# Expert weights split ahead of a group's eviction, the dense output evicted tile by tile, and the first rows' high parts made by ScalarE

### Which function is being tuned?

```python
# 1. attn_out = gated linear attention (a recurrence over S=768), reshaped to x (3072, 384)
# 2. mixture of experts, 8 experts, each row goes to one:
for e in range(E):                       # w1 (8, 384, 1024), w2 (8, 1024, 384)
    h = np.maximum(x[mask] @ w1[e], 0.0)
    out[mask] = gate_w[mask, None] * (h @ w2[e])
# 3. dense gated layer on the 3072 rows: w_gate, w_val (384, 1536), w_out (1536, 384)
g = x @ w_gate
silu = g * (1.0 / (1.0 + np.exp(-g)))
return (silu * (x @ w_val) @ w_out)
```

### What was edited?

`expert_high(w + AHEAD)` is issued ahead of `y_out` in a group's first step. In the dense stage the last `dn` of a group signals each of its three tiles, ScalarE evicts each by itself, GpSimd scatters each as it is copied, and the next group's first `dn` waits for its tiles one by one. The high parts of the first group's rows are made by ScalarE instead of VectorE, and ahead of ScalarE's first two dense loads. `up` takes its three products in another order, and waits for the low part of the rows only ahead of the third. The last waits for the stored output stand in SyncE's queue instead of GpSimd's.

```diff
+        UP_PRODUCTS = ((1, 0), (0, 0), (0, 1))
+        def down_done(eng, w):
+            g, f = divmod(w, FFC)
+            if f == FFC - 1:
+                eng.wait_ge(s_ot, TG * (g + 1))
+            else:
+                eng.wait_ge(s_o, w - g + 1)
...
             for g in range(NG):
-                pool.wait_ge(s_ob, g + 1)
                 for i in range(TG):
                     t = g * TG + i
+                    pool.wait_ge(s_ob, t + 1)
                     pool.indirect_dma_start(
                         out[:, :], bass.IndirectOffsetOnAxis(sorted_id[:, t:t + 1], 0),
                         osb[:, g % 2, i, :], None).then_inc(s_out[g % 2], 16)
-            for i in range(2):
-                pool.wait_ge(s_out[i], 16 * TG * (NG // 2))
...
             for g in range(1, NG):
                 load_group_yT(g)
+            for i in range(2):
+                sp.wait_ge(s_out[i], 16 * TG * (NG // 2))
...
-                nc.vector.tensor_copy(high, psum[:, x_bank(t, k), 0:GE]).then_inc(s_xh, 1)
+                if t > 0:
+                    nc.vector.tensor_copy(high, psum[:, x_bank(t, k), 0:GE]).then_inc(s_xh, 1)
...
                     if w >= 2:
-                        dve.wait_ge(s_o, w - 1)
+                        down_done(dve, w - 2)
...
                 for w in first_steps(t):
                     relu(w)
+                    if prepared_ahead(w):
+                        expert_high(w + AHEAD)
                     if w % FC == 0 and 0 < t < NG:
                         y_out(t - 1)
-                    if prepared_ahead(w):
-                        expert_high(w + AHEAD)
...
+            for k in range(KC):
+                act_e.wait_ge(s_xTp, k + 1)
+                nc.scalar.activation(x_p[:, 0, 0, k], psum[:, x_bank(0, k), 0:GE], ACT.Copy).then_inc(s_xh, 1)
             for j in range(2):
                 dense_load(j)
...
-                act_e.wait_ge(s_o, (g + 1) * FFC)
                 if g == 0:
                     act_e.wait_ge(s_yall, 1)
                 if g >= 2:
                     act_e.wait_ge(s_out[g % 2], 16 * TG * (g // 2))
-                nc.scalar.activation(osb[:, g % 2, :, :], psum[:, 4:7, 0:DM], ACT.Copy).then_inc(s_ob, 1)
+                for i in range(TG):
+                    act_e.wait_ge(s_ot, g * TG + i + 1)
+                    nc.scalar.activation(osb[:, g % 2, i, :], psum[:, 4 + i, 0:DM], ACT.Copy).then_inc(s_ob, 1)
...
                     if f == 0:
-                        pe.wait_ge(s_xT, KC * t + k + 1)
-                    for n, (i, j) in enumerate(PRODUCTS):
+                        pe.wait_ge(s_xh, KC * t + k + 1)
+                    for n, (i, j) in enumerate(UP_PRODUCTS):
+                        if f == 0 and j == 1:
+                            pe.wait_ge(s_xT, KC * t + k + 1)
...
-                if f == 0 and g > 0:
-                    pe.wait_ge(s_ob, g)
                 for i in range(TG):
+                    if f == 0 and g > 0:
+                        pe.wait_ge(s_ob, (g - 1) * TG + i + 1)
...
-                last.then_inc(s_o, 1)
+                    if f == FFC - 1:
+                        last.then_inc(s_ot, 1)
+                    elif i == TG - 1:
+                        last.then_inc(s_o, 1)
```

More of the change, by code:

```diff
@@ L338, in build @@
         s_o = sem("group_out_in_psum")
-        s_ob = sem("group_out_copied")
+        s_ot = sem("tile_out_in_psum")
+        s_ob = sem("tile_out_copied")
         s_out = [sem(f"group{i}_stored") for i in range(2)]
```

### Where does the old version spend its time?

The page is one execution under the profiler, slowest core; times in us unless marked ns, Lnnn a source line. Parts: engine busy times, 40 slices in busy tenths (PEclk is TensorE's granted clock), DMA queues, the critical chain, the costliest instruction groups (busy, mean ns, idle before and its releaser), DMA issues.

```text
span 1014.8 us, 15470 instructions
## 1 busy us (share of the span) xinstructions
PE 930.0 (92%) x5986; PEld 883.4 (87%) x5986; DVE 561.4 (55%) x963; ACT 370.8 (37%) x517; POOL 178.7 (18%) x207
## 2 busy tenths in 40 slices
PE   1587999999958999999999999999999999999994
PEld 0476888788848999999998999999999999999994
DVE  6977767765455665566644544454454444445432
ACT  7976788856443444444441011111101110010110
POOL 6233333432843221100000010010101010010101
PEclk9797999999968999999999999999999999999998
DMA  9997661630258987766421010000001010000000
GB/s 171 159 154 115 76 127 18 93 59 1 102 174 288 298 271 219 233 203 204 134 80 51 1 47 1 24 24 24 25 1 47 1 39 8 25 24 1 25 1 23
DMA packets 201782, 90.57 MB, mean 89 GB/s; under 512 B 150479, under 2 KB 196831, under 8 KB 201700
## 3 DMA queue, kind: packets, MB, share of 16 engines
q1 hardware_dynamic: 188772, 62.92, 27.9%
q0 software_dynamic: 4288, 14.18, 4.1%
q10 hardware_dynamic: 8640, 12.39, 3.7%
HBM read 69.72 MB, written 19.72 MB: 88 GB/s over the span
## 4 chain that ended last, share of the span: by engine, by line
PE 79%; ACT 5%; DVE 5%; issue 4%; DMA 2%; SPq 2%; POOL 1%; ACTq 0%; DVEq 0%; POOLq 0%
PE psum L1831 27%; PE psum L1843 15%; PE psum L1782 9%; PE psum L1795 9%; PE psum L1630 4%; PE psum L1639 4%; PE psum L1620 2%; PE psum L1675 2%; PE psum L1656 2%; PE psum L1609 2%; PE psum L1678 2%; PE psum L1611 1%; SPq L621 1%; ACT group_work L1539 1%; ACT L1294 1%
## 5 line engine op out<-in xcount | busy, mean ns | idle before, releaser
L1831 PE MATMUL psum<-xT_parts,w_parts 128*128 128x384 f32 x1728 | 318.5, 337 | 1.5 <-DVE xT_parts L1266 1.5
L1831 PEld LDWEIGHTS psum<-xT_parts,w_parts 128*128 128x128 f32 x1728 | 303.9, 188 | 1.8 <-issue 1.8
L1275 DVE TENSOR_TENSOR group_work<-group_work,psum 128x384 f32<-128x384 f32 x96 | 53.3, 555 | 239.3 <-ACT group_work L1588 239.2
L1588 ACT ACTIVATE group_work<-psum 128x384 f32<-128x384 f32 x96 | 47.2, 491 | 364.2 <-PE psum L1831 359.5
L1843 PE MATMUL psum<-w_parts,act_parts 128*128 128x384 f32 x864 | 168.0, 338 | 6.0 <-DVE act_parts L1283 6.0
L1843 PEld LDWEIGHTS psum<-w_parts,act_parts 128*128 128x128 f32 x864 | 152.4, 188 | 8.9 <-DVE act_parts L1283 8.9
L1782 PE MATMUL psum<-xT_parts,expert_parts 128*128 128x400 f32 x576 | 119.6, 353 | 4.0 <-DVE expert_parts L1218 3.5
L603 POOL DMA_INDIRECT out<-group_work,sorted_id x24 | 23.5, 979 | 547.4 <-ACT group_work L1594 542.5
L1795 PE MATMUL psum<-act_parts,expert_parts 128*128 128x400 f32 x576 | 115.0, 344 | 0.0
L1782 PEld LDWEIGHTS psum<-xT_parts,expert_parts 128*128 128x128 f32 x576 | 104.5, 191 | 7.0 <-DVE expert_parts L1218 5.9
L1795 PEld LDWEIGHTS psum<-act_parts,expert_parts 128*128 128x128 f32 x576 | 105.0, 188 | 0.2
(11 more groups left out here) (198 smaller groups left out, 1050.7 us busy)
## 6 DMA issues: line engine op xcount, KB each, us to landing
group_work<-in_w SPq DMA_DIRECT2D x128, 192.0 KB, 3.3
yT_scratch<-group_work ACTq DMA_DIRECT2D x8, 600.0 KB, 4.3
arena<-in_q SPq DMA_DIRECT2D x24, 192.0 KB, 4.1
arena<-in_k SPq DMA_DIRECT2D x24, 192.0 KB, 4.2
arena<-in_v SPq DMA_DIRECT2D x24, 192.0 KB, 4.4
x_scratch<-x_all SPq DMA_DIRECT2D x24, 192.0 KB, 1.9
group_work<-yT_scratch SPq DMA_DIRECT2D x8, 576.0 KB, 3.7
xs_scratch<-group_work POOLq DMA_DIRECT2D x7, 576.0 KB, 5.2
```

What stands on the lines that cost most here:

```text
L1275: link(nc.vector.tensor_tensor(sig[:, w % 2, :], sig[:, w % 2, :], psum[:, w % 2, 0:GW], ALU.mult))
L1831: last = nc.tensor.matmul(psum[:, b, 0:GW], wt[:, i, k, f * P:(f + 1) * P], x_p[:, j, g % 2, k, 0:GW], start=(k == n == 0), stop=(k == KC ...
```

### What were the times without the change?

| what | value |
|---|---|
| timed, median of 3 | 1014.14 us (1013.7 to 1015.86) |
| profiled execution, its own time | 1016.58 us |
| profiled execution, span | 1014.8 us |
| TensorE matmul busy | 930.0 us (92%) |
| VectorE busy | 561.4 us (55%) |
| ScalarE busy | 370.8 us (37%) |
| GpSimd busy | 178.7 us (18%) |
| TensorE in the chain that ended last | 79% of the span |
| granted clock, 400 to 1000 us | 1.00 |

### What happened to the run time?

Run time went down by 1.1%.

The changed kernel took 1003.27 us (median of 4, 1000.92 to 1003.52), the kernel before 1013.92 us in the same comparison (median of 4, 1013.01 to 1015.86). The ratio is 0.9887, with a 95% interval from 0.9866 to 0.9908: 10.65 us less by the medians.

The account below looks back on a forecast made before the run. TensorE was taken as nearly full where the change acts, stopping only at group boundaries. Gains of 4.2 (expert), 4.2 (dense), 1.9 (end) and 0.8 us (first rows) sum to 11.1 us, giving 1003.0 us, range 1000.0 to 1007.0.

Parts of the forecast that it names:

- The main mechanism: Expert and dense stages: TensorE is nearly full and stops only at group boundaries, so the gain is what those stops cost.
- Expert stage: Group boundaries: high part made in ScalarE's idle time removes 7 stops, 3.5 us, with about 0.1 us per restart: 4.2 us.
- Dense stage: Group boundaries: eviction by tiles brings the sigmoid about 0.6 us earlier and hides nearly each stop: 4.2 of 4.8 us.
- The end: After the last matmuls: tile-wise copying starts the scatters at 1002.5 instead of 1004.43, gaining 1.9 us.
- the move of the last waits from GpSimd to SyncE: End of the kernel: may save a little more; nothing counted.
- First rows: Start of expert stage: two engines make the third low part ready about 1.0 us sooner; 0.8 us gain counted.
- The loss forecast for the delayed dense loads: First rows: ScalarE's delayed dense loads may take back some of the 1.0 us, leaving 0.8 us.
- The rival way to a slower time: Expert stage: high part waits for weights, delays evictions over 0.8 us, `down` stops seven times; 1019 us; chance of slower 0.02.

### Why was the prediction right?

The forecast was 1003.0 us with a range from 1000.0 to 1007.0; the measured time is 1003.27. The main mechanism was right, in both stages. That the sum came out within 0.5 us (11.1 forecast, 10.65 measured) is in part luck: three terms were too small, and the fourth, as the profiles show it, had the wrong sign.

The main cause of the gain is that TensorE no longer stops at the seven group boundaries of the expert stage, and stops much less at the seven of the dense stage. With the weight's high part put ahead of the eviction and nothing else, the kernel took 1008.21 us against 1013.55; with the dense output evicted and scattered by tiles and nothing else, 1007.05. Those two edits are 5.3 us (3.6 to 7.6) and 6.5 us (4.0 to 7.9, of which 1.6 lie at the end).

**Expert stage, forecast 4.2 us, measured 5.3.** The mechanism was as stated: ScalarE had over a microsecond of idle time ahead of the eviction, the high part (0.84 us) fits into it, and the seven waits for a weight's low part vanish. The term was sized from the matmuls' own wait, 0.5 us each and 0.1 for restarting. A group took 28.60 us before and 27.84 after, so each boundary was worth 0.76. That is nearer the idle time of TensorE's weight loads than that of its matmuls. The waits of the weight loads in the kernel before, from 340 to 530 us, hold the same seven stops:

```profile
PEld psum L1782 <- DVE expert_parts L1218: 5.9, 7, 0.9
```

0.84 us each, where the matmuls' wait shows 0.50: in the unbroken stretches a step's first weight load starts 0.18 us ahead of its first matmul, and after a stop both start together.

**Dense stage, forecast 4.2 us, measured 4.4 to 4.6.** The sigmoid had stood behind a copy of 1.14 us. With the copy in three parts only the last third is in its way, and the matmuls' waits for the activations fell from 6.0 us to 1.6, of which 1.2 are the last step's. The weight loads' waits, from 560 us on, in the kernel before and in the changed one:

```profile
PEld psum L1843 <- DVE act_parts L1283: 8.0, 8, 1.5
...
PEld psum L1858 <- DVE act_parts L1292: 3.6, 8, 1.5
```

They too fell by 4.4 us. Without the last step's 1.5 some 2.1 us are left, 0.3 at each of the seven boundaries, which the matmuls' waits don't show.

**The end, forecast 1.9 us, measured 3.4.** The first scatter starts 1.66 us after the last matmuls' start, in place of 3.29: 1.6 us, close to what was counted. But the move of the last waits from GpSimd to SyncE was counted as nothing and is worth 1.8 us: with these waits back on GpSimd alone, from the start of the last scatter to the end of the span it took 7.91 us, with them on SyncE 6.07. A change to which no row gave a price was set to zero, where the 7.8 us between the last scatter and the end should have asked for an upper bound.

**First rows, forecast a gain of 0.8 us, none found.** This is the term whose step failed: it counted a gain at the start of the expert stage as a gain at the end. The step itself is quicker: the first ReLU comes 0.4 to 0.7 us sooner after the transposes. But some 20 us later TensorE already waited for the second group's rows, in a stretch in which the DMA engines are full, so what is gained ahead of that wait can't reach the end. The kernel before:

```profile
PE psum L1754 <- DMA group_work<-xs_scratch: 2.5, 1, 2.5
```

This wait was in the profile and was not set against the term. It grew to 4.4 us in the changed kernel, and the rows came 1.3 us later, counted from the first rows' last transposes; in all five kernels with this edit the stretch between is 0.6 to 2.5 us longer than in the three without. The edit alone gave 1016.18 us against 1013.55, by the medians a loss of 2.6 us, with an interval from 1.3 us gained to 4.2 lost; so the profiles speak against the 0.8 us, and the timed runs don't exclude it. The sum of the others points the same way: 5.3, 6.5 and SyncE's 1.8 make 13.6 us, and all together gave 10.65, with intervals of some 2 us to either side of each. The change without its first-rows edit was not run. The loss forecast for the delayed dense loads was real in kind: in one profiled execution ScalarE waited 3.71 us for the first of them and TensorE 1.96 for ScalarE.

After the wait for these rows the granted clock fell to 0.50 for some 2 us in the changed kernel, which cost another 1.3 us. It is not clear that the longer wait did this: with the weights put first alone the rows came in time, the wait was 2.7 us, and the clock fell as well, while in the kernel before (2.5) and with the tiles alone (2.6) it stayed at 1.00.

By pieces of the two profiles, the expert boundaries give 5.3 us, the dense stage 4.6, the earlier scatters 1.6 and SyncE's wait 1.8; the later rows take back 1.3 and the clock 1.3. That is 10.7 us, and the medians differ by 10.65. That they meet so closely is chance: two kernels with the same code in the stretch from the first rows to the dense stage differed there by 2.9 us between their profiles. The spans differ by 13.1 us, of which 2.5 lie before the expert stage, in work that no edit touches and that varied by up to 5.6 us between profiles.

The rival way to a slower time, an eviction pushed back by the high part so that `down` stops, did not come about: the eviction starts 1.62 us after the ReLU, 1.63 before.

What stays open is why the second group's rows come 1.3 us later. Issuing the first two dense loads earlier left the wait at 4.6 us. With ScalarE's fourth dense load issued later, behind the rows' load, the rows landed 21.3 us after the first rows' last transposes, against 21.2 in the kernel before and 22.5 in the changed one. That makes the order of these two loads the likely cause; but the time, 1003.42 us, was no shorter, and the one profile was disturbed earlier by the wait of 3.71 us.

### What carries over to other kernels?

When an engine serves both the next step's operand and a group's eviction in program order, look at whether it idles ahead of the eviction: work with its inputs ready goes there, and an eviction cut by tiles lets the next step's work through. Size a stop of TensorE by the idle time of its weight loads, not by the matmuls' wait alone: here a stop of 0.84 us by the former and 0.50 by the latter was worth 0.76. Before counting a gain at the start of a stage, look for the next wait for a DMA downstream: it can swallow the gain. And add up a forecast's terms with their own checks, since a sum can be right with a term of the wrong sign.

### What did the runs show of the hardware?

The end of the program depends on which queue waits last for the output. Eight kernels split without overlap: 7.82 to 7.92 us from the last scatter's start to the end of the span with the wait in GpSimd's queue, which had issued the scatters, and 5.99 to 6.07 with it in SyncE's. Why GpSimd's end is slower was not tried.

After TensorE's wait for the second group's rows the granted clock stayed at 1.00 in the kernel before (2.5 us of waiting) and with the tiles alone (2.6), and fell to its lower level with the weights first alone (2.7), in the changed kernel (4.4), with the first rows alone (4.3), with the dense loads ahead (4.6) and with the last waits back on GpSimd (5.3). The length of the wait alone doesn't sort them: with ScalarE's fourth dense load later, where TensorE had no wait for these rows but a stop of 1.96 us before 317.9 us, the clock stood at 0.58 and 0.56 in the next two stretches of 2 us. After the fall, the stretch from the first third of these rows to the second took 5.0 to 5.4 us in place of 3.8, and 6.5 us in the kernel with the last waits back on GpSimd.

A stop of TensorE shows shorter in its matmuls than in its weight loads: seven stops in the expert stage were 3.5 us by the one and 5.9 by the other, and taking them away shortened the groups by 0.76 us each, 5.3 in all.
